# Forming the gates of two feed-forward layers in place in the PSUM bank

**Profiler page.** The page is one execution under the profiler, slowest core; times in us unless marked ns, Lnnn a source line. Parts: engine busy times, 40 slices in busy tenths (PEclk is TensorE's granted clock), DMA queues, the critical chain, the costliest instruction groups (busy, mean ns, idle before and its releaser), DMA issues.

```text
span 1889.1 us, 33204 instructions
## 1 busy us (share of the span) xinstructions
PE 1781.6 (94%) x13168; PEld 1769.6 (94%) x13168; DVE 1056.1 (56%) x2253; ACT 592.7 (31%) x1393; POOL 173.3 (9%) x136
## 2 busy tenths in 40 slices
PE   4799998998989989989998799999999999999999
PEld 3799998998989989989998799999999999999999
DVE  6787785785866957858767733333333333333332
ACT  3333332332333323323334333322333223332322
POOL 4510110011001100110013400000000000000000
PEclk8899998998999989989999899999999999999999
DMA  5320111002020110020003200000000000000000
GB/s 172 102 72 27 60 37 62 27 23 74 24 74 14 37 61 23 28 74 25 26 1 137 92 26 26 11 14 25 25 25 25 25 25 25 25 25 25 25 14 13
DMA packets 55009, 78.04 MB, mean 41 GB/s; under 512 B 3712, under 2 KB 36480, under 8 KB 54912
## 3 DMA queue, kind: packets, MB, share of 16 engines
q1 hardware_dynamic: 54912, 76.56, 12.6%
HBM read 57.67 MB, written 18.87 MB: 41 GB/s over the span
## 4 chain that ended last, share of the span: by engine, by line
PE 80%; DVE 13%; issue 3%; ACT 2%; DMA 1%; DVEq 0%; SPq 0%; ACTq 0%
PE acc_ps L451 38%; PE h_ps L442 38%; DVE g_lo L755 4%; PE score_ps L466 2%; DVE gate L762 2%; DVE bent L767 1%; DVE gate L772 1%; DVE v_sum L808 1%; PE score_ps L486 1%; DVE row_sum L851 1%; PE att_ps L478 1%; DVE row_max L836 1%; ACT g_hi L634 1%; ACT wout_hi L638 1%; DVE prob L844 1%
## 5 line engine op out<-in xcount | busy, mean ns | idle before, releaser
L451 PE MATMUL acc_ps<-g_hi,wout_hi 128*128 128x288 f32 x2048 | 622.3, 304 | 47.0 <-DVE g_lo L755 38.1
L451 PE MATMUL acc_ps<-g_hi,wout_lo 128*128 128x288 f32 x2048 | 610.9, 298 | 20.9 <-issue 20.9
L442 PE MATMUL h_ps<-x_hi,win_hi 128*128 128x288 f32 x2048 | 615.8, 301 | 2.4 <-POOL win_lo L399 1.4
L442 PE MATMUL h_ps<-x_lo,win_hi 128*128 128x288 f32 x2048 | 609.9, 298 | 0.0
L451 PE MATMUL acc_ps<-g_lo,wout_hi 128*128 128x288 f32 x2048 | 609.5, 298 | 0.0
L442 PE MATMUL h_ps<-x_hi,win_lo 128*128 128x288 f32 x2048 | 607.4, 297 | 0.0
L755 DVE TENSOR_TENSOR g_lo<-gate,g_hi 128x288 fp32r<-128x288 f32 x512 | 303.9, 593 | 258.9 <-ACT g_hi L634 256.9
L451 PEld LDWEIGHTS acc_ps<-g_hi,wout_hi 128*128 128x128 f32 x2048 | 390.7, 191 | 52.2 <-DVE g_lo L755 42.4
L451 PEld LDWEIGHTS acc_ps<-g_hi,wout_lo 128*128 128x128 f32 x2048 | 391.0, 191 | 22.6 <-issue 22.6
L442 PEld LDWEIGHTS h_ps<-x_hi,win_hi 128*128 128x128 f32 x2048 | 390.1, 190 | 2.8 <-POOL win_lo L399 1.6
L451 PEld LDWEIGHTS acc_ps<-g_lo,wout_hi 128*128 128x128 f32 x2048 | 391.0, 191 | 0.0
(11 more groups left out here) (98 smaller groups left out, 986.7 us busy)
## 6 DMA issues: line engine op xcount, KB each, us to landing
stage<-kT SPq DMA_DIRECT2D x16, 576.0 KB, 5.8
q_sb<-qT SPq DMA_DIRECT2D x16, 576.0 KB, 3.9
x2T_scratch<-prob SPq DMA_DIRECT2D x16, 576.0 KB, 4.0
x_lo<-x2T_scratch SPq DMA_DIRECT2D x16, 576.0 KB, 4.5
yT<-prob SPq DMA_DIRECT2D x16, 576.0 KB, 3.3
stage<-v SPq DMA_DIRECT2D x8, 1024.0 KB, 8.7
stage<-w_in SPq DMA_DIRECT2D x8, 1024.0 KB, 5.0
stage<-w_out SPq DMA_DIRECT2D x8, 1024.0 KB, 5.3
```

What stands on the lines that cost most here:

```text
L442: last = nc.tensor.matmul(h_ps[:, j % 2, 0:T], w[:, c, j * P:(j + 1) * P], x[:, par, c, :], start=(c == 0 and i == 0), stop=(c == KT - 1 a ...
L451: last = nc.tensor.matmul(acc_ps[:, m, 0:T], w[:, j, m * P:(m + 1) * P], g[:, j % GRING, :], start=(j == 0 and i == 0), stop=(j == FT - 1 ...
```

**Old kernel.**

| what | value |
|---|---|
| median of three runs | 1889.63 us |
| the profiled execution (span) | 1889.1 us |
| TensorE (PE) matmul busy | 1781.6 us (94%) |
| VectorE (DVE) busy | 1056.1 us (56%) |
| ScalarE (ACT) busy | 592.7 us (31%) |
| GpSimd (POOL) busy | 173.3 us (9%) |
| PE busy, DVE busy in 1300 to 1500 us (layer 2) | 200.00 and 66.42 of 200 us, 1507 matmuls |
| PE busy, DVE busy in 640 to 760 us (layer 1) | 112.21 and 85.10 of 120 us |
| PE busy, DVE busy in 1000 to 1060 us (weights split, change of layer) | 47.05 and 46.60 of 60 us |
| PE idle before the second product, waiting for g_lo, whole span | 38.1 us |
| one bend on ACT, one rounding on ACT | 410 ns, 432 ns |

**Reference program.**

```python
def _moe_ref(x, w_in, w_out) -> np.ndarray:       # layer 1
    h = x @ w_in
    beta = 1.0
    neg = h <= -beta
    pos = h >= beta
    mid = ~neg & ~pos
    g = np.where(pos, h, np.where(neg, 0.0, (h + beta) ** 2 / (4.0 * beta)))
    ...
    return (g @ w_out).astype(np.float32)

def _moe2_ref(x, w_in, w_out) -> np.ndarray:      # layer 2
    h = x @ w_in
    g = h - np.tanh(h)
    return (g @ w_out).astype(np.float32)
```

**Change tried.** Layer 1's gate is computed as max(((clip(h, -1, 1) + 1)/2)^2, h): VectorE clips h from PSUM into `bent`, ScalarE squares it, and VectorE takes the maximum with h and writes it over h in the PSUM bank. Layer 2's h - tanh(h) is also written over h. The rounding and the subtraction that gives g_lo read the PSUM bank, and the buffer `gate` is gone. TensorE may write a bank of h again only when g_lo of the tile that was in it is done; before, the wait was for the bend (layer 1) or the gate (layer 2).

```diff
-        gate = sb("gate", [P, 2, T])
...
-                        pe.wait_ge(gate_done if layer == 2 or (switch and j >= FT + 2) else bent_done, t0 + j - 1)
+                        pe.wait_ge(g_split, t0 + j - 1)
                         first_product(j % FT, 1 - par if nxt else par)
...
-                act.wait_ge(h_done, t + 1)
                 if layer == 1:
-                    nc.scalar.activation(bent[:, j % 2, :], h_ps[:, j % 2, 0:T], ACT.Relu, bias=1.0).then_inc(bent_done, 1)
+                    act.wait_ge(clip_done, t + 1)
+                    nc.scalar.activation(bent[:, j % 2, :], bent[:, j % 2, :], ACT.Square, bias=0.5,
+                                         scale=0.5).then_inc(bent_done, 1)
...
-                nc.scalar.copy(g_hi[:, j % GRING, :], gate[:, j % 2, :]).then_inc(g_hi_done, 1)
+                nc.scalar.copy(g_hi[:, j % GRING, :], h_ps[:, j % 2, 0:T]).then_inc(g_hi_done, 1)
...
-                nc.vector.tensor_tensor(g_lo[:, j % GRING, :], gate[:, j % 2, :], g_hi[:, j % GRING, :].bitcast(F32),
+                nc.vector.tensor_tensor(g_lo[:, j % GRING, :], h_ps[:, j % 2, 0:T], g_hi[:, j % GRING, :].bitcast(F32),
                                         ALU.subtract).then_inc(g_split, 1)
...
             def clip(t, j):
+                dve.wait_ge(h_done, t + 1)
+                nc.vector.tensor_scalar(bent[:, j % 2, :], h_ps[:, j % 2, 0:T], 1.0, -1.0, ALU.min,
+                                        ALU.max).then_inc(clip_done, 1)
+
+            def gate1(t, j):
                 dve.wait_ge(bent_done, t + 1)
-                nc.vector.tensor_scalar(gate[:, j % 2, :], bent[:, j % 2, :], 0.5, 1.0, ALU.mult,
-                                        ALU.min).then_inc(clip_done, 1)
-
-            def excess(t, j):
-                dve.wait_ge(clip_done, t + 1)
-                nc.vector.tensor_tensor(bent[:, j % 2, :], bent[:, j % 2, :], gate[:, j % 2, :],
-                                        ALU.subtract).then_inc(excess_done, 1)
-
-            def gate1(t, j):
-                dve.wait_ge(excess_done, t + 1)
-                nc.vector.tensor_tensor(gate[:, j % 2, :], gate[:, j % 2, :], bent[:, j % 2, :],
-                                        ALU.mult).then_inc(gate_done, 1)
+                nc.vector.tensor_tensor(h_ps[:, j % 2, 0:T], h_ps[:, j % 2, 0:T], bent[:, j % 2, :],
+                                        ALU.max).then_inc(gate_done, 1)
 
             def gate2(t, j):
 
                 dve.wait_ge(bent_done, t + 1)
-                nc.vector.tensor_tensor(gate[:, j % 2, :], h_ps[:, j % 2, 0:T], bent[:, j % 2, :],
+                nc.vector.tensor_tensor(h_ps[:, j % 2, 0:T], h_ps[:, j % 2, 0:T], bent[:, j % 2, :],
                                         ALU.subtract).then_inc(gate_done, 1)
```

More of the change, by code:

```diff
@@ L175, in build @@
         clip_done = sem("clip_done")
-        excess_done = sem("excess_done")
         gate_done = sem("gate_done")
@@ L602, in _ @@
                 if j >= 2:
-                    pe.wait_ge(bent_done, j - 1)
+                    pe.wait_ge(g_split, j - 1)
                 first_product(j, 0)
@@ L624, in bend @@
             def bend(t, j, layer):
-                act.wait_ge(h_done, t + 1)
                 if layer == 1:
-                    nc.scalar.activation(bent[:, j % 2, :], h_ps[:, j % 2, 0:T], ACT.Relu, bias=1.0).then_inc(bent_done, 1)
+                    act.wait_ge(clip_done, t + 1)
+                    nc.scalar.activation(bent[:, j % 2, :], bent[:, j % 2, :], ACT.Square, bias=0.5,
+                                         scale=0.5).then_inc(bent_done, 1)
                 else:
+                    act.wait_ge(h_done, t + 1)
                     nc.scalar.activation(bent[:, j % 2, :], h_ps[:, j % 2, 0:T], ACT.Tanh).then_inc(bent_done, 1)
@@ L939, in block_body @@
                                 attention(att, s, 1 - par, 1)
-                            excess(t0 + j, j % FT)
-                            if att is not None:
                                 attention(att, s, 1 - par, 2)
@@ L990, in _ @@
             clip(0, 0)
-            excess(0, 0)
             gate1(0, 0)
@@ L994, in _ @@
             clip(1, 1)
-            excess(1, 1)
             gate1(1, 1)
```

**After the run.** Change in run time: -1.5%.

The kernel after takes 1861.15 us (median, 1858.06 to 1861.54), against 1888.55 us for the kernel before on the same chip: a ratio of 0.9848, 95% interval [0.9832, 0.9864] (the quotient of the two medians is 0.9855). The forecast was 1881 us with a range of 1871 to 1897 us; the way was right, the size was not. The profiled execution spans 1859.8 us, against 1889.1 us before.

A forecast was written before the change was run, and what follows sets the result against it. TensorE was taken to bound the kernel: 1889.6 us, less 12 us of waits and 1.5 us of slower clock, plus 4.7 us for the later release, gave about 1881 us, with a range of 1871 to 1897 us.

The forecast's parts named there:

- 12 us of waits: TensorE's waits for g_lo during weight splits: nearly all of 8.8 us and about half of 8.0 us would go.
- 1.5 us of slower clock: TensorE's slower clock around its waits for g_lo: 1 or 2 us would go with the waits, 1.5 in the sum.
- 4.7 us for the later release of the bank: TensorE's wait before a first product: 4 us in blocks where VectorE sums values, 0.7 us in the prologue.
- the waits at the change of layer: TensorE's waits for g_lo while GpSimd splits weights there: 8.8 us, nearly all of which would go.
- the 8.0 us for g_lo: TensorE's waits for g_lo in the first block: 8.0 us, about half of which would go.
- "About half" in the first block: Only about half of the first block's 8.0 us of TensorE waits would go, as weights arrive no sooner.
- 4 us in the blocks that sum values: In seven or eight blocks where VectorE also sums and places values, g_lo ends about 0.5 us too late: 4 us.
- 0.7 us at the start: In the prologue, the later release of the bank costs TensorE 0.7 us.
- The wait that was forecast: TensorE's wait before a first product, coming 1.6 us earlier in the chain; 4 us in summing blocks, 0.7 in the prologue.
- VectorE's saved operation: In layer 1, one VectorE operation fewer per tile: about 0.37 us x 256, or 95 us, nearly all off the path.
- Layer 2 as it is: In layer 2, TensorE is busy 200.00 of 200 us; the new wait has 4.8 us of room, so nothing changes.
- The slower side: PSUM subtraction still held 4.6 us, sixteen weight splits costing up to 1 us more each: about 1902 us; slower chance 0.2.

**Why the prediction was right in its way and wrong in its size.**

The sum was 1889.6 us, less 12 us of waits and 1.5 us of slower clock, plus 4.7 us for the later release of the bank. The step that failed is the price of what GpSimd's weight splits cost TensorE: 13.5 us in the sum, some 44 to 50 us by the runs. The 4.7 us was too small as well, 17 to 20 us by the runs. The two errors partly cancel, so the forecast is 20 us off instead of over 30; that it came so near is luck.

- **The main cause.** The gain comes from VectorE no longer being held up while GpSimd splits weights. Before, a subtraction with both inputs in SBUF lasted until a 4.6 us GpSimd operation had ended, and so did the clip; with the gate in PSUM the longest subtraction fell from 5346 to 460 ns. With the gates put back in SBUF, and all else as after, the kernel took 1925.07 us instead of 1861.15. With GpSimd's split cut to 1/16, and TensorE using the rounded weights again in place of the remainders left out, the kernel before gained 55 us and the kernel after 5. The prediction had assumed that SBUF operands are held up by GpSimd and that an operand in PSUM frees them; that step was right.
- **What the holds cost.** The prediction priced them at about 12 us of TensorE's waits and 1 or 2 us of slower clock. That term was too small by a factor of more than three. Cutting the splits gives some 47 to 50 us for what the change removed; the 334 more matmuls that TensorE does in the two stretches, 30 to 110 and 980 to 1080 us, give an estimated 44 us. Three errors made it. First, the waits at the change of layer were read only from 1000 to 1045 us (8.8 us), which left out the later splits, at 1054 and 1071 us; up to 1080 us the waits are 17.0 us. Second, in the first block only the waits for g_lo were counted. VectorE also computes the attention's probabilities there, these queue behind a held subtraction, and TensorE waits for them too, which it no longer does in the kernel after, nor in the kernel before with the splits cut. Beside the 8.0 us for g_lo, the waits in 30 to 110 us before have this line (total, times, longest):

```profile
PE score_ps L466 <- DVE prob L844: 6.4, 2, 4.6
```

  Third, the lower clock costs about half as much as the idle time, on top of it. In 980 to 1080 us before, at a mean granted clock of 0.91, TensorE was busy 82.97 us with 559 matmuls, which take 559 x 0.1327 = 74.2 us at the 2.4 GHz level of layer 2 (granted clock 1.00): an estimated 8.8 us went to the lower clock beside 17.0 us of idle time. In 30 to 110 us, at 0.86, it was 60.36 - 374 x 0.1327 = 10.7 us of clock beside 19.6 us of idle time. The better reading would have been matmuls done in a window against those of a window of layer 2: it contains both losses.
- **"About half" in the first block, since weights arrive no sooner.** This fell. The kernel after is 19.5 us ahead by 288.06 us, where it reaches the turn of the loop that the kernel before reaches at 307.56 us. The weights did arrive sooner: the last split of the first block starts at 101.61 us before and at 81.82 us after, 19.8 us earlier, since ScalarE rounds them between the tiles' work and the holds had delayed that too.
- **What the later release costs.** The prediction said 4 us in the blocks that sum values, and 0.7 us at the start. Measured with the split cut in both kernels, which takes most of the holds away, the change costs 20.0 us, and 17.2 us by the profiled spans: 2.6 us before the first turn, 9.4 us over the next four pairs of blocks and 5.2 us after. The wait that was forecast is there, 1.1 us a pair (TensorE before a first product, for g_lo), and 12.1 us in 11 waits over the whole kernel after. But the later release costs more than this wait: with the gates in SBUF, letting TensorE write the bank once the gate is done gave back 1.7 us a pair, from 129.7 to 127.9 us. That is 6.9 of the 10.3 us that the four pairs lost.
- **What the sum put at nothing: the new order of the operations.** With the gates in SBUF and the release at the gate, the four pairs still take 3.4 us more than before, and the whole kernel 14.2 us more. No single operation of this was isolated; the chain at the end of a block shows one candidate. ScalarE now bends only what VectorE has clipped, VectorE clips only after its own copies of the sums, and ScalarE's copies of the sums queue behind that bend; TensorE waits 0.5 us for them at a block's end. At the turn, the chain from VectorE's copy to the next second product took 4.2 us before (555.78 to 560.00) and 6.0 us after (539.59 to 545.61). Start, duration and piece, before and then after (the last piece shown is the second product itself):

```profile
555.78 0.05 DVE prob L786
...
556.16 0.31 DVE gate L762
...
557.48 0.44 ACT g_hi L634
...
560.00 2.28 PE acc_ps L451 x8
```

```profile
539.59 0.05 DVE prob L781
...
539.97 0.46 DVE bent L762
...
541.08 0.40 ACT prob L645
541.48 0.35 ACT g_hi L634
...
543.19 0.48 DVE h_ps L767
543.69 0.41 ACT g_hi L634
...
545.61 2.28 PE acc_ps L449 x8
```

  Before, one chain of clip, excess (r - c), product, rounding and subtraction stands between; after, ScalarE's copy of the sums (L645) comes into it, and two tiles' roundings instead of one. The longer chain doesn't turn into time one for one: with the gates in SBUF and the release at the gate it takes 6.5 us (556.24 to 562.70), and the four pairs cost only 3.4 us over before. Its share of the 20 us stays open.
- **VectorE's saved operation.** The prediction called its 95 us nearly all off the path. Right that it is off the path, though the fall is larger, as it holds the vanished holds too: VectorE's busy time fell from 1056.1 to 914.9 us, and the new formula with three VectorE operations, but the gates in SBUF and the release at the gate, took 1905.70 us against 1891.08 of the kernel before.
- **Layer 2 as it is.** Right: 1507 matmuls in 1300 to 1500 us in both kernels, TensorE busy 200.00 us.
- **The slower side.** It assumed that a subtraction from PSUM would still be held, so that the release of the bank waits for it, at up to 1 us for each of sixteen splits and 1902 us in all. The case itself did not come. With the gates in SBUF and the release at g_lo the kernel took 1925.07 us. The price per split was about right: against the same kernel with the release at the gate, 14.0 us go outside the four pairs, 0.9 us a split. The rest of the difference to before is the 6.9 us that this release costs within the four pairs, and the 14.2 us of the new formula and order, which this estimate too put at nothing.

**What to carry to other kernels.**

When GpSimd and VectorE work at the same time, look at the maxima of VectorE's durations, not their means, and match the long ones with GpSimd's timeline: an operation with both inputs in SBUF, or a one-input one in its fast form, can take as long as a GpSimd operation lasts. Putting one input of every operation in the chain into PSUM removed this here; with the old formula, where only the rounding and the subtraction read the gate from PSUM, the hold moved to the operations before them (1897.35 us against 1861.15). To price a stall of TensorE, count the matmuls that a window lacks, since the lower clock around the stalls cost about half as much as the idle time here, on top of it; and when a buffer is reused in place, price its later release in every block (1.7 us a pair here, where the wait in the profile showed 1.1), and look at each queue that a new order of operations puts into the chain.

**What the runs showed of the hardware.**

- A held VectorE operation waits out the whole GpSimd operation and is not slowed in proportion: 4.55 to 4.7 us behind most weight splits, whose own time stays the same (4647 and 4584 ns on average before, 4667 and 4621 ns after). The longest, 5.35 us from 90.25 us on, began while GpSimd's normalisation still ran (to 90.76 us) and lasted over the whole split behind it (to 95.28 us). Kinds seen held: two SBUF inputs with either output type (g_lo 5.3 us, and 4.65 us for r - c of the old formula when only the gate lay in PSUM), and the clip from SBUF to SBUF that takes 0.30 us when free (4.7 us). None with an input in PSUM was seen held. The longest hold left in the kernel after is of an operation with both inputs in SBUF, at 3.10 us where 0.76 us is usual:

```profile
1021.42 3.10 DVE L882 TENSOR_TENSOR x_lo<-x_lo,x_hi 128x576 fp32r<-128x576 f32 x1
```

  This is what the Trainium skill states in "SBUF — State Buffer", section "Who interferes with whom": a VectorE instruction with two SBUF inputs contends with a GpSimd one that reads SBUF, an instruction in a 2-port mode contends with GpSimd too, and in that case the one that issues second "fully blocks". The traces of this case agree, with holds of 4.6 us for the subtraction and 4.7 us for the clip; that the clip's fast form is a 2-port mode is taken from its 303 ns and isn't shown.
- GpSimd's small operation, the tail of the normalisation, took 742 ns on average before and 416 ns after, with the same work. It goes with the formula and not with the weight splits: with the splits cut it stays 742 ns before and 415 ns after, and it is 734 ns with the old formula written into the bank and 414 and 415 ns in the two kernels with the new formula and the gates in SBUF. That is in line with a hold in the other direction, by the operations with two SBUF inputs that the new formula leaves out; no run isolated it.
- A clip of 288 float32 columns takes 303 ns (median) from SBUF to SBUF and 448 ns from PSUM to SBUF. The slower form was the better one here: it was never seen held.
